# Level scores as 64x64 matmuls on the four quarters of the array

## The edit

Each level is now computed as 64x64 matmuls: a head of a pair takes the upper or the lower half of the array's rows (and its own bank of `sc`), a half (64) of K's 128 steps takes the left or the right half of the columns. `qx` loses its zeros and its block-diagonal form. A level fills half of both banks, so TensorE waits for the merge of the level directly before. Level 1 moves from slice 0 to slice 1 of a chunk. The heads in `A` are kept in another order.

```diff
-PE_AT = {0: ["s0", "s1"], 3: ["s2"], 4: ["s3"], ...
+PE_AT = {0: ["s0"], 1: ["s1"], 3: ["s2"], 4: ["s3"], ...
-        qx = sb("qx", [P, 2, 2, NP, 2, C // 2])
+        qx = sb("qx", [P, 2, 2, NP, C // 2])
...
-                src = half(Q[:, c[1] % 2], m, 1)
-                for hf in range(2):
-                    r = slice(64 * hf, 64 * hf + 64)
-                    act.activation(dst[r, :, :, hf, :].rearrange("p s a (t m) -> p (s a) t m", m=m),
-                                   src[r].rearrange("p s (a t) m -> p (s a) t m", a=NP),
-                                   ACT.Copy).then_inc(qx_rdy, 1)
+                act.activation(dst.rearrange("p s a (t m) -> p s (a t) m", m=m), half(Q[:, c[1] % 2], m, 1),
+                               ACT.Copy).then_inc(qx_rdy, 1)
...
-                    sc[:, s % 2].rearrange("p (h j m) -> p h j m", h=H, m=m)).then_inc(masked, 1)
+                    sc[:].rearrange("p g (a w) -> p (g a) w", w=C)[:, :, 0:C // 2]
+                    .rearrange("p h (j m) -> p h j m", m=m)).then_inc(masked, 1)
...
-                        mm = pe.matmul(sc[:, 0, 2 * a:2 * a + 2], qk[:, a * C:(a + 1) * C], heads[:],
+                        mm = pe.matmul(sc[:, 0, a:H:NP], qk[:, a * C:(a + 1) * C], heads[:],
...
-                pe.wait_ge(qx_rdy, n * 14 + 2 * s)
-                pe.wait_ge(masked, floor(n * 8 + s - 1))
+                pe.wait_ge(qx_rdy, n * 7 + s)
+                pe.wait_ge(masked, n * 8 + s)
...
                 for a in range(NP):
-                    cols = slice(a * C, (a + 1) * C)
                     for pl in range(2):
-                        mm = pe.matmul(sc[:, s % 2, cols], K[:, s % 2, pl, cols],
-                                       qx[:, s % 2, pl, a].rearrange("p h t -> p (h t)"), start=(pl == 0), stop=(pl == 1))
+                        for sh in range(2):
+                            for hf in range(2):
+                                r, o = slice(64 * hf, 64 * hf + 64), slice(64 * sh, 64 * sh + 64)
+                                mm = pe.matmul(sc[o, hf, a * C:a * C + C // 2],
+                                               K[r, s % 2, pl, a * C + 64 * sh:a * C + 64 * sh + 64],
+                                               qx[r, s % 2, pl, a], start=(pl == 0), stop=(pl == 1))
...
-                            terms.append((vpad[:, at:at + P], A[:, h]))
+                            terms.append((vpad[:, at:at + P], A[:, h % 2 * NP + h // 2]))
...
-                    for i, what in enumerate(PE_AT.get(j % SLC, []) if att else []):
-                        if moe and j == J1 and i == 1:
-                            transpose_acc(G)
+                    for what in PE_AT.get(j % SLC, []) if att else []:
                         attend(att[0], att[1] * CT + j // SLC, what)
                     if moe and j == J1:
-                        if not att:
-                            transpose_acc(G)
+                        transpose_acc(G)
                         mlp_in(G, j, moe[1])
```

More of the change, by code:

```diff
@@ L35 @@
 SPITCH = 192
-PE_AT = {0: ["s0", "s1"], 3: ["s2"], 4: ["s3"], 6: ["s4"], 7: ["s5"], 9: ["s6"], 10: ["s7"],
+PE_AT = {0: ["s0"], 1: ["s1"], 3: ["s2"], 4: ["s3"], 6: ["s4"], 7: ["s5"], 9: ["s6"], 10: ["s7"],
          12: ["t"], 13: ["y"], 14: ["u"]}
@@ L640, in level_q @@
                 dve.wait_ge(q_rdy, n * 8 + l + 1)
-                dve.wait_ge(qx_rdy, n * 14 + 2 * l + 2)
+                dve.wait_ge(qx_rdy, n * 7 + l + 1)
                 dve.tensor_tensor(q, q, block_decay(c, l, 0), ALU.mult).then_inc(q_rdy, 1)
```

## What the kernel has to compute

```python
# q, k, v, a_re, a_im: (4, 8, 768, 48)
scale = np.minimum(mag, 0.999) / (mag + 1e-06)      # mag = |a|
ar, ai = a_re * scale, a_im * scale
for t in range(S):
    S_re, S_im = ar * S_re - ai * S_im + kv[t], ar * S_im + ai * S_re
    y[:, :, t] = np.einsum('bhd,bhde->bhe', q[:, :, t], S_re)
# x: (3072, 384), the heads side by side
for e in range(4):                                   # w1 384 x 1024, w2 1024 x 384
    out += p[:, e:e + 1] * (np.maximum(x @ w1[e], 0.0) @ w2[e])
h = out @ w_in                                       # 384 x 2048
result = np.maximum(0.01 * h, h) @ w_out             # 2048 x 384
```

## Baseline

| | |
|---|---|
| median of 3 runs | 1922.01 us |
| profiled execution | 1920.99 us |
| its span | 1919.3 us |
| TensorE matmul busy | 1745.4 us (91%) |
| VectorE busy | 1365.9 us (71%) |
| ScalarE busy | 824.8 us (43%) |
| matmuls of the level scores (L831), busy | 354.0 us |
| all matmuls of the chain that ended last | 68% of the span |

### One profiled run, no edit

How to read it: one execution, slowest core, us unless ns; L and a number is a source line. 1 busy time by engine, 2 the same in 40 slices (tenths; PEclk the granted TensorE clock), 3 DMA queues, 4 the chain that set the end, 5 groups by cost and what they waited for, 6 DMA issues and landing times.

```text
span 1919.3 us, 31256 instructions
## 1 busy us (share of the span) xinstructions
PE 1745.4 (91%) x11304; PEld 1728.5 (90%) x11304; DVE 1365.9 (71%) x2516; ACT 824.8 (43%) x1618; POOL 266.3 (14%) x287
## 2 busy tenths in 40 slices
PE   0545689899999999999999999999999999999999
PEld 0545689899999999999999999999999999999998
DVE  7988996787776877877776866877866967842221
ACT  1454445354444444454354454454444444442222
POOL 3443332230110110110110110110110110100000
PEclk9776799999999999999999999999999999999999
DMA  3676598786665675666665675665665675556866
GB/s 66 189 242 183 182 335 274 274 297 205 195 200 185 182 215 173 183 209 189 187 205 171 185 216 183 182 202 187 192 202 171 196 214 180 167 182 205 270 215 220
DMA packets 154648, 389.04 MB, mean 203 GB/s; under 512 B 17024, under 2 KB 47744, under 8 KB 152192
## 3 DMA queue, kind: packets, MB, share of 16 engines
q1 hardware_dynamic: 154496, 387.04, 64.5%
HBM read 344.51 MB, written 42.47 MB: 202 GB/s over the span
## 4 chain that ended last, share of the span: by engine, by line
PE 68%; DVE 5%; issue 3%; ACT 2%; DMA 1%; DVEq 0%; SPq 0%; ACTq 0%
PE ops L922 26%; PE hps L908 25%; PE sc L831 10%; PE yps L870 4%; PE sc L883 1%; DVE n_mw L586 1%; ACT qx L428 1%; PE sc L820 1%; DVE hid L799 1%; PE sc L845 1%; DMA wb<-split 1%; PE ops L933 0%; DVE turn L589 0%; ACT act_t L510 0%; ACT K L441 0%
## 5 line engine op out<-in xcount | busy, mean ns | idle before, releaser
L922 PE MATMUL ops<-wb,hid 128*128 128x384 f32 x3456 | 677.6, 342 | 36.7 <-DVE acc L754 14.1
L922 PEld LDWEIGHTS ops<-wb,hid 128*128 128x128 f32 x3456 | 598.3, 190 | 44.7 <-issue 40.4
L908 PE MATMUL hps<-xt,wa 128*128 128x384 f32 x2304 | 443.5, 336 | 6.2 <-DMA wa<-split 4.3
L831 PE MATMUL sc<-qx,K 128*128 128x128 f32 x2688 | 354.0, 289 | 70.1 <-ACT qx L428 33.2
L908 PEld LDWEIGHTS hps<-xt,wa 128*128 128x128 f32 x2304 | 405.5, 189 | 7.2 <-DMA wa<-split 5.1
L831 PEld LDWEIGHTS sc<-qx,K 128*128 128x128 f32 x2688 | 344.2, 204 | 73.7 <-ACT qx L428 42.8
L799 DVE TENSOR_TENSOR hid<-act_t,hid 128x384 fp32r<-128x384 f32 x384 | 213.8, 557 | 251.3 <-ACT act_t L510 182.3
L510 ACT ACTIVATE hid<-hps 128x384 fp32r<-128x384 f32 x256 | 125.3, 490 | 506.6 <-PE hps L908 506.4
L428 ACT ACTIVATE qx<-Q 64x512 f32<-64x512 f32 x336 | 213.4, 635 | 48.0 <-DVE Q L627 41.4
L908 PE MATMUL hps<-x2t,wa 128*128 128x384 f32 x1152 | 219.2, 337 | 3.0 <-DMA wa<-split 1.6
L669 DVE COPY_PREDICATED A<-masks,sc 128x512 f32<-128x512 int32 x168 | 149.5, 890 | 79.7 <-PE sc L831 79.6
(11 more groups left out here) (80 smaller groups left out, 1498.9 us busy)
## 6 DMA issues: line engine op xcount, KB each, us to landing
wa<-split SPq DMA_DIRECT2D x384, 384.0 KB, 4.1
wb<-split SPq DMA_DIRECT2D x384, 384.0 KB, 3.4
split<-w_split SPq DMA_DIRECT2D x48, 768.0 KB, 5.5
ins<-heads_in SPq DMA_DIRECT2D x48, 384.0 KB, 7.2
w_raw<-w SPq DMA_DIRECT2D x64, 192.0 KB, 4.5
vd<-values SPq DMA_DIRECT2D x24, 192.0 KB, 3.7
out<-acc SPq DMA_DIRECT2D x8, 576.0 KB, 4.6
w_raw<-w_in SPq DMA_DIRECT2D x16, 192.0 KB, 5.9
```

The lines of the kernel that those rows point to most:

```text
L831: mm = pe.matmul(sc[:, s % 2, cols], K[:, s % 2, pl, cols], qx[:, s % 2, pl, a].rearrange("p h t -> p (h t)"), start=(pl == 0), stop=(pl = ...
L908: mm = pe.matmul(hps[:, j % 2, 0:TB], w[:, a, k], x[:, c, k], start=(k + a + c == 0), stop=(k == KT_ - 1 and a == 1))
L922: mm = pe.matmul(ops[:, t, 0:DM], hid[:, j % RH, a, t * C:(t + 1) * C], wb[:, j % RB, c], start=first and a + c == 0, stop=last and a == 1)
```

## Timing with the edit

Run time went down by 2.2%.

The kernel takes 1880.41 us (median of 4 runs, 1875.23 to 1883.89) against 1921.3 us before: 0.9778 of it, 95% interval 0.9757 to 0.9799, so 41 us less. The profiled execution took 1875.23 us, the fastest of the four; its span is 1873.5 us, 45.8 us under the span before.

The account below looks back on a forecast made before the run. From about 240 us TensorE was taken to set the pace. 1922 + 60 (change of shape) + 10 (waits for merges) - 7 (single Q copy) = 1985 us, 8 in 10 between 1860 and 2140 us.

Parts of the forecast that it names:

- the row halves overlap, and the column halves hardly: Level scores on TensorE: two quarters work at a time, so a level takes 1.7 us, no gain.
- a 64x64 pass costs half of a 128x128 one: Level-score matmuls on TensorE: 53 ns a pass, half of 106, as the weight load sets the interval, not the stream.
- the run-out at a change of shape: TensorE entering and leaving each level: 0.18 us each way, 0.36 us a level, +60 us over 168 levels.
- the count of levels: Attention's level scores: 24 chunks with seven levels each, 168 in all, multiplied the per-level cost or gain.
- the new wait: Each level on TensorE waits for the merge before it: some tenths of a us a chunk, +10 us.
- 7 us from the single copy of Q: One compact Q copy replaces two, taking away part of TensorE's 33 us of waits behind those copies: -7 us.
- The rival case: Level scores: four quarters at once, 1.21 us a level, 82 us back, 1843 us; faster by over 0.2% had 0.38.

## Review

### Why the prediction was wrong

The forecast was 1985 us, slower than the 1922 us before; measured are 1880 us, faster. The main cause is that all four quarters of the array work at once: a level of scores holds TensorE for 1.09 us instead of 1.70. The sum of what the traces show is 147 x 0.61 = 90 us gained by shorter levels, less 16 us for the change of the array's shape and 27 us for new waits: 47 us, and the span fell by 45.8.

- **The step that failed: "the row halves overlap, and the column halves hardly".** From this followed a level of 1.7 us, no gain. The level takes 1.09 us, 17.0 ns for each of 64 passes. With the same matmuls ordered so that only row halves work side by side a pass took 28.8 ns, with only column halves also 28.8 ns, with neither 52 ns: both kinds of halves overlap, and together they give 52 / 17.0 = 3.1 of the 4 that are possible. The kernel took 1956, 1963 and 2187 us in these orders instead of 1880. With the row halves alone, the case that the prediction took for likely, it is slower than before: the overlap of the column halves as well, which the prediction did not expect, makes the change a gain. The Trainium skill ("TensorEngine Tiling (Array Packing)", Key Properties) says that tiles work independently, loads and matmuls in parallel; these runs agree for 64x64 tiles, short of the full factor.
- **Right in size, half shown in its reason: a 64x64 pass costs half of a 128x128 one.** 53 ns were estimated; one quarter at a time measured 52 ns. The reason given was that the load of the weights sets the interval and not the stream, as matmuls that stream 2 columns take 101 ns and those that stream 128 take 106. But with 128 columns streamed in place of 64 and the weights kept, the interval rose from 17.0 to 29.8 ns, so the stream sets it too once it is the longer of the two. The Trainium skill ("TensorE: Matmul & The Clock Gate", LDWEIGHTS) says that the load's time goes by the columns and not by the rows; no run here parts the two, as the change halves both.
- **Mis-sized: the run-out at a change of shape.** 0.36 us a level were put in, as the difference of a pass's duration and its interval, twice. The trace has 0.09 us at entry and 0.02 at exit, 0.11 us. So half of the 0.18 us was lost at entry at most, and next to nothing of it at exit. The term was 60 us and is 147 x 0.11 = 16 us. The Trainium skill ("TensorEngine Tiling (Array Packing)", Key Properties) says that changing the mode drains TensorE; at most these 0.11 us of it show here.
- **Mis-sized: the count of levels.** The term for the change of shape, and the case in which all four quarters work at once, were counted for 168 levels. In the first three chunks attention runs alone, and a shorter level gains nothing there: the first MLP matmul starts at 219.00 us instead of 219.80, so 147 levels count. With levels of 3.34 us, one quarter at a time, that matmul starts at 264.81 us; the slack of that stage has an end.
- **Right in sign, too small: the new wait.** 10 us were put in for the wait of each level for the merge directly before it. These waits cost about 2.4 us in a block of three chunks, and the move of level 1 to slice 1 opened 1.5 us idle behind the transposes of `acc`, which level 1 used to fill: 3.9 us a block, 27 us in seven. The prediction missed this idle time altogether. It also did not see why level 1 was moved: with level 1 left in slice 0 TensorE waits 1.7 us and more for the level-0 merge in each chunk, the granted clock falls from 0.964 to 0.954, and the kernel takes 1925 us, no faster than before.
- **Wrong: 7 us from the single copy of Q.** 31 of the 33 us of waits behind those copies stood once, at the start; there TensorE now waits 33 us for the level-0 merge instead. ScalarE's busy time fell from 824.8 to 703.3 us, off the path.
- **The rival case, in which all four quarters load and stream at once,** had 1.21 us a level, as 0.85 for the passes and 0.36 for the change of shape. It is 1.09 + 0.11 = 1.20 us, so the size was right by luck, two errors that cancel, and its 1843 us is too low for the count of levels and the missing waits.

What the changed kernel would take with levels as long as before can be estimated from its order by rows (a level of 1.84 us, 1955.93 us): each us of level cost 101 us in the kernel between 1.09 and 1.84 us a level and 154 us between 1.84 and 3.34, so a level of 1.70 us would give 1934 to 1942 us, 12 to 20 us above the kernel before. The shorter level gives 54 to 62 us back. That these 12 to 20 us are less than the 16 and 27 us above is in part that merges come late only for short levels; the rest is open.

### What to carry to other kernels

Where small contractions and small outputs meet, order the matmuls so that neighbours lie in different quarters of the array: order alone decided between 17, 29 and 52 ns a pass here. Then look at what the layout takes away: using both banks for one level removed the double buffering (one bank is filled while the other is read), and a wait that was met for free is one of 1.7 us for level 1 unless the step is moved one slice later. A faster step on the pacing engine is worth its full size only until the next engine's results arrive late: with 147 levels beside the MLPs a us of level cost 129 us there while levels were long (3.34 against 1.84 us) and only 97 us where they were short (1.84 against 1.09).

### What the runs showed of the hardware

- Four 64x64 quarters give 17.0 ns a pass (64 columns) and 29.8 ns with 128 columns streamed: a quarter of the lone pass (13.3, 26.5) and 3 to 4 ns more. Two quarters give 28.8 ns, by rows as by columns; one quarter at a time takes 52 ns. The order of the matmuls in the program alone decides which of these it is.
- A stricter wait alone in the kernel before cost 1.0467 of the time, and with the waits the granted clock went down, from 0.97 to 0.954 over the run. The timeline of that run at level 1 of a block's third chunk shows one such place:

```profile
1013.81 0.95 PE L820 MATMUL sc<-heads,qk 128*128 128x2 f32 x8
1016.39 3.43 PE L831 MATMUL sc<-qx,K 128*128 128x128 f32 x16 [1.63 <-issue]
1019.57 1.83 PE L922 MATMUL ops<-wb,hid 128*128 128x384 f32 x9
```

  TensorE had stood idle for 1.63 us, and the 16 passes that take 1.70 us at 2.4 GHz took 3.18 us, nearly as at 1.2 GHz: the granted clock from 1016.39 to 1019.50 us is 0.53, and 1.00 in the 4.4 us behind it. In one block of three chunks, which took 9.7 us more, levels were 3.0 us longer, most of it in this way, and the rest is waiting.
